# q and k with two tokens to a row in half of the partitions, transposed as 64x64 products between the product with v and the scores

### What does this kernel compute?

```python
def _attn_ref(q, k, v):                       # q, k, v: (4, 8, 576, 64) float32
    B, H, S, D = q.shape
    chunk = 64
    nc = S // chunk
    q_c = q.reshape(B, H, nc, chunk, D)       # k_c and v_c likewise
    scores = (1.0 / np.sqrt(D)) * np.matmul(q_c, k_c.transpose(0, 1, 2, 4, 3))
    scores = scores - np.max(scores, axis=-1, keepdims=True)
    attn = np.exp(scores)
    attn = attn / (np.sum(attn, axis=-1, keepdims=True) + 1e-09)
    return np.matmul(attn, v_c).reshape(B, H, S, D)

def reference(...):
    x = _attn_ref(q, k, v).transpose(0, 2, 1, 3).reshape(2304, 512)
    x = ((x @ w_a) * (x @ w_b)) @ w_out       # w_a, w_b: 512x1536, w_out: 1536x512
    h = x @ w_in                              # 512x2048
    P = a[0] + a[1]*h + a[2]*h**2 + a[3]*h**3
    Q = 1 + abs(b[0])*abs(h) + abs(b[1])*h**2
    return (P / (Q + 1e-6)) @ w_out2          # 2048x512
```

### What does the change do?

q and k of a unit now come as 64 rows of two consecutive tokens (pieces of 128 numbers), q into partitions 0 to 63 and k into 64 to 127 of the same slot. Each is transposed by 64x64 products with an identity, four quadrants in turn, and the copies out of PSUM put the even and odd tokens in order. These products stand between `times_v` and `scores`, instead of between the dense halves. The product with v moves to the lower half of banks 6 and 7, beside the scores, for all units from the fourth on, and waits on `sub_done` (the subtraction of the maximum from the scores) go with that in `times_v` and `round_x`. The order of work on ScalarE and VectorE changes, and the filling transposes (`keep_warm`) after the first are dropped.

```diff
 
+    def by_pair(x, chunk, n):
+        batch, c = divmod(chunk, NCH)
+        return x[batch, :, c * CH:(c + n) * CH, :].rearrange("h (p e) d -> p h (e d)", e=2)
+
     def straddles(unit):
...
 
-        def qk_raw(slot):
+        def qk_raw(slot, which):
             at = RING_AT + slot * 2 * D
-            return y_flat[:, at:at + D], y_flat[:, at + D:at + 2 * D]
+            return y_flat[which * CH:(which + 1) * CH, at:at + 2 * D]
 
...
 
+        def paired(x):
+            return x.rearrange("q (r p e) -> q r e p", p=CH, e=2)
+
+        def transposed(bank):
+            return ps[:, bank, :].rearrange("q (r e p) -> q r e p", p=CH, e=2)
+
         def grouped(x):
...
         def x_bank(u):
-            return 1 if u < RING else SC if u == RING else QT
+            return 1 if u < RING else SC
 
...
 
+            def load_pairs(x, dst, unit, loaded):
+                n = loads(unit)
+                rows = CH // n
+                for i in range(n):
+                    sp.dma_start(dst[i * rows:(i + 1) * rows, :].rearrange("p (h x) -> p h x", h=H),
+                                 by_pair(x, 2 * unit + i, 2 // n)).then_inc(loaded, 16)
+
             def load_qk(unit):
...
                     sp.wait_ge(qT_done, unit - RING + 1)
-                load(q, qk_raw(slot)[0], unit, q_loaded[slot])
+                load_pairs(q, qk_raw(slot, 0), unit, q_loaded[slot])
                 if unit >= RING:
                     sp.wait_ge(kT_done, unit - RING + 1)
-                load(k, qk_raw(slot)[1], unit, k_loaded[slot])
+                load_pairs(k, qk_raw(slot, 1), unit, k_loaded[slot])
 
...
 
-            def transpose_q(u):
+            def transpose_qk(u):
+
                 pe.wait_ge(q_loaded[u % RING], landed(u % RING, u))
+                pe.wait_ge(k_loaded[u % RING], landed(u % RING, u))
                 if u > 0:
                     pe.wait_ge(qT_copied, u)
-                if u > 2 * RING:
-                    pe.wait_ge(x_ready, u - RING + 1)
-                transposes(QT, qk_raw(u % RING)[0]).then_inc(qT_done, 1)
-
-            def transpose_k(u):
-                pe.wait_ge(k_loaded[u % RING], landed(u % RING, u))
-                if u > 0:
                     pe.wait_ge(kT_copied, u)
-                if u > 2 * RING:
-                    pe.wait_ge(x_ready, u - RING + 1)
-                transposes(KT, qk_raw(u % RING)[1]).then_inc(kT_done, 1)
-
-            def transpose_qk(u):
-                transpose_q(u)
-                transpose_k(u)
+                for r in range(HP):
+                    for e in range(2):
+                        to = slice(r * P + e * CH, r * P + (e + 1) * CH)
+                        for which in range(2):
+                            rows = slice(which * CH, (which + 1) * CH)
+                            for h in range(2):
+                                at = ((2 * r + h) * 2 + e) * CH
+                                last = nc.tensor.matmul(ps[h * HD:(h + 1) * HD, (QT, KT)[which], to],
+                                                        qk_raw(u % RING, which)[:, at:at + CH], ident[rows, rows],
+                                                        start=True, stop=True)
+                            if r == HP - 1 and e == 1:
+                                last.then_inc((qT_done, kT_done)[which], 1)
 
...
                     pe.wait_ge(sub_done, u)
-                if u == RING + 2:
-                    pe.wait_ge(x_ready, RING + 1)
+                if u >= RING + 2:
+                    pe.wait_ge(av_done, u - 1)
                 for r in range(HP):
...
                     pe.wait_ge(x_ready, u)
-                if u == RING:
-                    pe.wait_ge(sub_done, RING + 2)
-                elif u > RING:
-                    pe.wait_ge(qT_copied, min(u + RING, UNITS))
-                    pe.wait_ge(kT_copied, min(u + RING, UNITS))
+                if u >= RING:
+                    pe.wait_ge(sub_done, min(u + 2, UNITS))
                 vs = v_raw(u % RING)
...
                     if kk == PLAIN:
-                        pe.wait_ge(part_copied, DC * (MERGED - 1) + 2 if m == 0 else DC * MERGED + 1)
+                        pe.wait_ge(part_copied, DC * (MERGED - 1) + 3 if m == 0 else DC * MERGED + 1)
                         product_hi(a_b, first_operands(t, f, m))
...
                         if t > 0:
-                            pe.wait_ge(part_copied, DC * (t - 1) + 2)
+                            pe.wait_ge(part_copied, DC * (t - 1) + 3)
                     a_bank = ps[:, A_BANKS[f], 0:TILE]
...
                     if c == 3:
-                        pe.wait_ge(part_copied, DC * t + 3)
+                        pe.wait_ge(part_copied, DC * t + 2)
                     part_hi(t, 0, c)
...
             keep_warm(8)
-            transpose_q(0)
-            transpose_k(0)
-            keep_warm(3)
+            transpose_qk(0)
             scores(0)
-            transpose_q(1)
-            transpose_k(1)
-            keep_warm(3)
+            transpose_qk(1)
             scores(1)
-            transpose_q(2)
-            transpose_k(2)
-            keep_warm(6)
+            transpose_qk(2)
             scores(2)
             transpose_attn(0)
-            keep_warm(2)
-            transpose_q(3)
+            transpose_qk(3)
             times_v(0)
             transpose_attn(1)
-            transpose_k(3)
             first_unit_hi(0)
...
             scores(3)
+            transpose_qk(4)
             first_unit_lo(0)
-            transpose_q(4)
             transpose_attn(2)
             first_unit_hi(1)
-            transpose_k(4)
             first_unit_lo(1)
...
             scores(4)
+            transpose_qk(5)
             transpose_attn(3)
...
             first_half(0, 0, 1)
-            transpose_qk(5)
-            times_v(RING)
-            merged_half(0, 1, 0)
-            scores(RING + 2)
-            transpose_attn(RING + 1)
-            transpose_qk(2 * RING)
-            merged_half(0, 1, 1)
-            for p in range(2, PERIODS - 2):
+            for p in range(1, PERIODS - 2):
                 t, r = divmod(p, UPT)
                 times_v(p + 2)
+                transpose_qk(p + 5)
                 scores(p + 4)
...
                 merged_half(t, r, 0)
-                transpose_qk(p + 5)
                 merged_half(t, r, 1)
...
                     act.wait_ge(scores_done, u)
-                nc.scalar.copy(qT, ps[:, QT, :]).then_inc(qT_copied, 1)
+                nc.scalar.copy(paired(qT), transposed(QT)).then_inc(qT_copied, 1)
 
...
                     act.wait_ge(scores_done, u)
-                nc.scalar.copy(kT, ps[:, KT, :]).then_inc(kT_copied, 1)
+                nc.scalar.copy(paired(kT), transposed(KT)).then_inc(kT_copied, 1)
 
...
                 act.wait_ge(av_done, u + 1)
+                if u >= RING:
+                    act.wait_ge(sub_done, min(u + 3, UNITS))
                 nc.scalar.copy(x_unit(x_hi, u), raw_x(u)).then_inc(x_hi_done, 1)
...
             def copy_part(t, c):
-                act.wait_ge(part_done, DC * t + c + 1)
+                act.wait_ge(part_done, DC * t + max(c, 1) + 1)
                 nc.scalar.copy(y_flat[:, t * 4 * TILE + c * TILE:t * 4 * TILE + (c + 1) * TILE],
...
             split_first(0)
-            copy_q(3)
+            copy_qk(3)
             round_x(0)
...
             exp(2)
-            copy_k(3)
             round_x(1)
-            copy_q(4)
+            copy_qk(4)
             copy_attn(2)
             exp(3)
-            copy_k(4)
             round_x(2)
             split_first(1)
+            copy_qk(5)
             copy_attn(3)
...
             copy_b(0)
-            copy_qk(5)
-            split_first(3)
-            round_x(RING)
-            first_g(0)
-            for i in range(2 * G1, FIRSTS):
-                split_first(i)
-            copy_attn(RING + 1)
-            exp(RING + 2)
-            copy_qk(2 * RING)
-            copy_b(1)
-            for p in range(2, PERIODS - 1):
+            for p in range(1, PERIODS - 1):
                 t, r = divmod(p, UPT)
-                round_x(p + 2)
+                if p + 5 < UNITS:
+                    copy_q(p + 5)
                 if r > 0:
                     first_g(G1 * t + r - 1)
+                if p + 5 < UNITS:
+                    copy_k(p + 5)
+                round_x(p + 2)
+                exp(p + 4)
+                if p == 1:
+                    split_first(3)
+                if r == G1:
+                    copy_part(t, 1)
+                    copy_part(t, 0)
                 copy_attn(p + 3)
+                if p == 1:
+                    for i in range(2 * G1, FIRSTS):
+                        split_first(i)
                 if p == 9:
...
                     round_w(1, 1)
-                if r == G1:
-                    copy_part(t, 0)
-                    copy_part(t, 1)
-                exp(p + 4)
-                if p + 5 < UNITS:
-                    copy_qk(p + 5)
```

(15 more changed lines are left out.)

### What does the profiler show before the change?

The page is one execution under the profiler, slowest core; times in us unless marked ns, Lnnn a source line. Parts: engine busy times, 40 slices in busy tenths (PEclk is TensorE's granted clock), DMA queues, the critical chain, the costliest instruction groups (busy, mean ns, idle before and its releaser), DMA issues.

```text
span 886.0 us, 14842 instructions
## 1 busy us (share of the span) xinstructions
PE 875.7 (99%) x5848; PEld 828.9 (94%) x5848; DVE 676.1 (76%) x887; ACT 503.7 (57%) x769; POOL 381.4 (43%) x444
## 2 busy tenths in 40 slices
PE   8999999999999999999999999999999999999998
PEld 7899999999999999999999998999999999999996
DVE  5677865666666666665565989998999899988887
ACT  5656654444444444454444787786676676665662
POOL 0330244989899999979993033200111011100000
PEclk9999999999999999999999999999999999999999
DMA  9985201222222222242211300002000200000002
GB/s 189 216 188 114 62 26 54 66 58 62 72 72 72 72 72 67 66 119 72 72 48 49 101 7 1 1 14 82 1 1 1 95 1 1 0 1 36 37 36 108
DMA packets 104262, 53.40 MB, mean 60 GB/s; under 512 B 58880, under 2 KB 95744, under 8 KB 104192
## 3 DMA queue, kind: packets, MB, share of 16 engines
q1 hardware_dynamic: 104192, 52.45, 22.3%
HBM read 47.71 MB, written 4.72 MB: 59 GB/s over the span
## 4 chain that ended last, share of the span: by engine, by line
PE 80%; POOL 9%; DVE 4%; ACT 3%; DMA 2%; issue 2%; SPq 0%; DVEq 0%; ACTq 0%; POOLq 0%
PE ps L606 33%; PE ps L833 20%; PE ps L657 17%; POOL w L462 6%; PE ps L524 3%; DMA w<-in_moe_w_b 1%; DVE tmp L1499 1%; DMA tmp<-in_moe_w_b 1%; PE ps L587 1%; PE ps L594 1%; PE ps L595 1%; PE ps L599 1%; PE ps L753 1%; PE ps L561 1%; PE ps L757 1%
## 5 line engine op out<-in xcount | busy, mean ns | idle before, releaser
L606 PE MATMUL ps<-x_hi,w 128*128 128x384 f32 x864 | 230.6, 336 | 0.7 <-DVE tmp L1518 0.3
L833 PE MATMUL ps<-w,g_hi 128*128 128x512 f32 x576 | 177.6, 391 | 0.0
L606 PEld LDWEIGHTS ps<-x_hi,w 128*128 128x128 f32 x864 | 157.0, 188 | 3.2 <-DVE tmp L1518 0.7
L475 POOL TENSOR_TENSOR w<-w 128x512 fp32r<-128x512 f32 x32 | 47.5, 1491 | 231.4 <-ACT w L986 231.4
L606 PE MATMUL ps<-x_lo,w 128*128 128x384 f32 x432 | 144.7, 335 | 0.0
L657 PE MATMUL ps<-x_hi,w 128*128 128x384 f32 x480 | 133.9, 334 | 0.0
L606 PE MATMUL ps<-g_hi,w 128*128 128x384 f32 x480 | 127.0, 335 | 2.4 <-POOL w L469 2.3
L833 PEld LDWEIGHTS ps<-w,g_hi 128*128 128x128 f32 x576 | 107.4, 188 | 21.0 <-ACT g_hi L1223 0.4
L833 PE MATMUL ps<-w,g_lo 128*128 128x512 f32 x288 | 112.1, 392 | 0.0
L462 POOL TENSOR_TENSOR w<-w 128x256 fp32r<-128x256 f32 x112 | 87.5, 816 | 50.9 <-ACT w L973 49.8
L1376 DVE TENSOR_TENSOR y<-y,ps 128x384 f32<-128x384 f32 x120 | 64.2, 550 | 54.1 <-PE ps L606 54.0
(11 more groups left out here) (125 smaller groups left out, 1640.6 us busy)
## 6 DMA issues: line engine op xcount, KB each, us to landing
w<-in_moe_w_out SPq DMA_DIRECT2D x32, 256.0 KB, 3.2
out<-y SPq DMA_DIRECT2D x18, 256.0 KB, 2.0
y<-in_q SPq DMA_DIRECT2D x16, 256.0 KB, 4.4
y<-in_k SPq DMA_DIRECT2D x16, 256.0 KB, 4.7
y<-in_v SPq DMA_DIRECT2D x16, 256.0 KB, 5.0
w<-in_moe_w_a SPq DMA_DIRECT2D x16, 256.0 KB, 4.1
w<-in_moe_w_b SPq DMA_DIRECT2D x16, 256.0 KB, 4.5
w<-in_moe_w_in SPq DMA_DIRECT2D x16, 256.0 KB, 4.1
```

The lines of the kernel that those rows point to most:

```text
L475: nc.gpsimd.tensor_tensor(w2_at(w, fp, LO, i), w2_at(w32, fp, LO, i), w2_at(w, fp, HI, i), ALU.subtract).then_inc(w2_ready, 1)
L606: last = nc.tensor.matmul(dst, left, right, start=n == 0, stop=n == 3 * len(pairs) - 1)
L833: last = nc.tensor.matmul(out_bank(n), left[:, 2 * (m % 2) + e, u * P:(u + 1) * P], w[:, slot2(fp), right, DC * HALF + e * D:DC * HALF + ( ...
```

### What were the times without the change?

| | |
|---|---|
| median of 3 executions | 887.55 us (885.63 to 887.62) |
| profiled execution, own time | 887.79 us |
| its span | 886.0 us |
| TensorE (PE) matmul busy | 875.7 us, 99% |
| VectorE (DVE) / ScalarE (ACT) / GpSimd (POOL) busy | 76% / 57% / 43% |
| granted TensorE clock, mean | 1.0 |
| PE busy in 0-10, 10-20, 20-30 us | 8.18, 9.22, 8.92 us |
| PE busy in 40-140 us, in steps of 20 us | 20.00 us in each |
| DMA share and rate, 0-10, 10-20, 20-30 us | 1.00, 180 GB/s; 1.04, 212; 0.83, 212 |
| packets under 512 B | 58880 of 104262 |

### What was predicted before the run?

TensorE was taken to set the pace in the merged stage. Terms of +1.8, +7.6, +1 and -2 us summed to +8.4 us; forecast 896 us, range 889.5 to 901 (faster 0.05, same 0.08, slower 0.87).

### What happened to the run time?

The kernel now needs 2.8% more time.

The kernel after takes 911.13 us (median of 4, 909.45 to 916.0) against 886.69 us before (median of 4, 885.63 to 887.62): a ratio of 1.0285, 95% interval 1.0241 to 1.0329. It is slower by 24 us. The profiled execution spans 908.1 us against 886.0.

A forecast was written before the change was run, and what follows sets the result against it.

The forecast's parts named there:

- The new wait: Merged periods with r = 0: the dense product waits for the rounded attention output, 1.9 us idle four times, +7.6 us.
- The dearer transposes: Merged periods: 64 new instructions take about 1.04 us against about 0.88, 0.15 us more in some 12 periods, +1.8 us.
- The lost slack of the partial sums: Merged periods: partial sums lose the slack the transposes gave between the dense halves, put at +1 us.
- The start: Start of the kernel: TensorE idles 3.7 of the first 30 us, half of that put back, -2 us.
- q and k come in half as many packets: Loads in the start, while DMA is full: fewer packets, the reason given for the start's gain of 2 us.
- The dropped filling transposes: Not-slower case: with faster loads they shorten the start by 5 us, and dense work covers the rounding's wait; about 885.5 us.

The follow-up runs named there:

- The new form alone: Kernel before with only the new loads, 64x64 transposes and ordered copies; its order of work, banks, waits and filling transposes stay: 899.22 us, ratio 1.0141.
- one-column products: Kernel before with 28 idle 64x64 products of one column ahead of the transposes of k in units 0 to 5: 920.61 us, ratio 1.0394.

### Why was the prediction right in direction and far too small?

Forecast were 896 us, with a range of 889.5 to 901; measured were 911.1, against 886.7 before. Main cause: the kernel after is 24 us slower because the start, up to the product with v of unit 5, takes 13.2 us more and the merged periods behind it 11.2 us more. In the start TensorE now gets 64 small matmuls per unit for the transposes of q and k where it got 8, and runs out of instructions: 6.6 us of waits that no semaphore ends, before 0.9; the long ones end some 1.4 us after a packet of the instruction queue has landed. It also works at half clock for stretches (about 6.5 us by my estimate from durations), from the first transposes on, and its waits for copies and for k grew by 3.6 us. The time in the merged periods is lost mainly to the new wait of the dense product for the rounded attention output: four periods with it last about 1.95 us longer each, 7.8 us together, of which the profile shows 6.1 us as idle time of TensorE.

- **The new wait, forecast at four times 1.9 us, 7.6 in all, was right.** The four periods that begin a tile last 8.68 to 8.70 us instead of 6.73, and about 0.1 us of that is the dearer transposes: 1.85 us each, 7.4 in all. The waits show 1.6 us for one, since TensorE's last transposes still count as busy. With the new order alone, on the old 128x128 transposes, the wait was there too (6.5 us of idle time); with the new transposes in the old order it was gone. The chain of scores, maximum, subtraction and rounding could be added up from the durations before.
- **The dearer transposes, forecast at 0.15 us per period: near in size, for another reason.** An undisturbed second period of a tile takes 6.79 to 6.87 us, where it took 6.73, so 0.06 to 0.14 more. But with the old 128x128 transposes at the new place it took 7.03: the move costs 0.30, and the new form gives 0.16 to 0.24 of it back. In the old place, between the dense products, the new form cost 0.42 us per period. The forecast priced the form without its neighbours, and two opposite terms left about what it said.
- **The lost slack of the partial sums, put at 1 us without a row, about right.** The third period of a tile takes 7.14 us undisturbed, 0.3 more than the second; with the new transposes in the old order all periods took 7.15. That the partial sums are the reason was not tried. The merged periods also hold 1.3 us of waits for instructions, which the forecast did not have.
- **The start, forecast as a gain of 2 us, is the step that failed: it lost 13.2.** Two things were wrong in it. First, "q and k come in half as many packets": all packets fell from 104262 to 85837, but in the windows from 5 to 15 us, with DMA full, 213 and 216 GB/s moved where 220 and 218 had, so the loads won nothing. Second, I treated the start as idle time to be filled, and priced the 64 products by their time at full clock; what their number does to the supply of instructions was no term of the sum. With 28 idle products (56 matmuls) per unit added to the otherwise unchanged early loads and transposes of the kernel before, waits of 1.64 and 0.93 us appeared at the same two counts of matmuls (220 and 597) at which the changed kernel waited. That run lost 7.9 us in the start, 5.8 of it busy time.
- **The dropped filling transposes were put on the side of the gain.** They had kept TensorE's clock: without them the first 64 transposes of the changed kernel took 1.99 us, with them 1.16. With the new order on the old transposes, putting them back took the start's loss from 8.3 to 4.3 us and the kernel from 907.7 to 905.5 us. In the full change it won nothing (912.0 against 911.1 us): the clock fell behind the waits for instructions.

What is not settled: how much of the half clock follows from the waits for instructions. The new form alone loses 12 us in the start, 4.6 of it idle and 7.4 longer busy, with the clock down to 0.56 in one window; but the run with the idle products had such waits and kept its clock at 1.0, so such a wait need not pull it down. And no run here lightened the data loads to see whether full DMA queues make the packets of instructions late. That they do is my reading of the timing (the waits thin out once the first loads are through) and was not tried.

After the merged stage 2.2 us came back, one of them in the waits of the dense products for weights that GpSimd prepares (2.3 us before, 1.2 after).

### What carries over to other kernels?

Price a new form of a product by its count of instructions as well as by its time, above all in a start, where 64 quick products in place of 8 made TensorE wait here. When a buffer moves beside another in a PSUM bank, follow each new wait to the first product that needs the data in the same period; that chain can be added up from the profile before. Before fillers are dropped, ask what else keeps TensorE busy there: an engine that idles at the start may pay twice, once idling and once at half clock, as here with the new order on the old transposes (8.3 us lost without fillers, 4.3 with).

### Unexpected of the hardware

- A wait can belong to a position in TensorE's instruction stream: behind matmuls 220 and 597 in four kernels with different work, each a cut through identical instructions with no semaphore between, and each ending 1.35 to 1.67 us after a 16 KB packet of the instruction queue had landed.
- Fifty-six 64x64 products of one column took 3.42 us in one quadrant at full clock (61 ns each) and 6.13 at half; with 64 columns in four quadrants they went in 1.04 us at full clock (19 ns each). With the one-column products the granted clock stood at 0.50, its 1.2 GHz level, from 10 to 35 us, though PE was busy for over 97% of each window. The Trainium skill, "TensorE: Matmul & The Clock Gate", Part 1, ties the clock to how busy the PE has been; here it stood low though the profile counts PE as busy.
- With rows of 512 B for q and k into half of the partitions, the core's DMA traffic as a whole was no faster from 5 to 15 us than with rows of 256 B into all of them (213 to 216 against 218 to 220 GB/s).
